# Loads, keys, value sums and vector orders moved at the start of an attention and experts kernel

**Trace summary.** One profiled execution on the slowest core, in us unless ns is written; L12 is line 12 of the kernel. 1 busy time (PEld: TensorE's weight loads), 2 busy tenths in 40 slices (PEclk: granted clock), 3 DMA queues, 4 the chain that ended last, 5 costly groups with the idle time before them and its releaser, 6 DMA issues.

```text
span 684.6 us, 14484 instructions
## 1 busy us (share of the span) xinstructions
PE 667.7 (98%) x5749; PEld 570.5 (83%) x5749; DVE 324.7 (47%) x652; ACT 175.9 (26%) x310; POOL 196.3 (29%) x246
## 2 busy tenths in 40 slices
PE   7689999999999999999999999999999999999997
PEld 5588999999988888888888888888888887888886
DVE  6868687775221323333231513232655455645454
ACT  3231111111331112411112311214432234323231
POOL 7997675763340002600003500005400004300000
PEclk9999999999999999999999999999999999999999
DMA  8775555451540000310001400002300002001001
GB/s 248 194 257 177 179 148 150 120 147 36 191 133 1 0 0 23 125 36 0 0 0 46 138 0 0 0 0 73 111 1 0 0 0 92 1 0 46 30 16 46
DMA packets 26255, 47.33 MB, mean 69 GB/s; under 512 B 4145, under 2 KB 15586, under 8 KB 26082
## 3 DMA queue, kind: packets, MB, share of 16 engines
q1 hardware_dynamic: 25970, 46.30, 22.1%
q10 hardware_dynamic: 240, 0.39, 0.2%
HBM read 43.12 MB, written 2.38 MB: 66 GB/s over the span
## 4 chain that ended last, share of the span: by engine, by line
PE 88%; POOL 4%; issue 2%; DVE 2%; DMA 2%; ACT 1%; SPq 0%; POOLq 0%; DVEq 0%
PE psW L898 10%; PE psW L899 10%; PE psW L900 10%; PE psYH L899 8%; PE psYH L900 8%; PE psYH L898 8%; PE psAB L899 6%; PE psAB L900 6%; PE psAB L898 6%; PE psH L899 4%; PE psH L900 4%; PE psH L898 4%; POOL w_lo L443 2%; PE psAB L934 2%; PE psYH L968 1%
## 5 line engine op out<-in xcount | busy, mean ns | idle before, releaser
L443 POOL TENSOR_TENSOR w_lo<-raw,w_hi 128x768 fp32r<-128x768 f32 x48 | 90.3, 1896 | 349.3 <-ACT w_hi L783 349.3
L898 PE MATMUL psW<-h_hi,w_hi 128*128 128x512 f32 (+1 forms) x384 | 136.6, 356 | 0.5 <-DVE h_lo L751 0.4
L900 PE MATMUL psW<-h_hi,w_lo 128*128 128x512 f32 (+1 forms) x384 | 134.1, 349 | 0.0
L899 PE MATMUL psW<-h_lo,w_hi 128*128 128x512 f32 (+1 forms) x384 | 134.1, 349 | 0.0
L898 PEld LDWEIGHTS psW<-h_hi,w_hi 128*128 128x128 f32 x384 | 72.5, 189 | 12.6 <-issue 0.9
L900 PEld LDWEIGHTS psW<-h_hi,w_lo 128*128 128x128 f32 x384 | 72.6, 189 | 9.3
L899 PEld LDWEIGHTS psW<-h_lo,w_hi 128*128 128x128 f32 x384 | 72.6, 189 | 9.2
L708 DVE SCALAR_TENSOR_TENSOR h_lo<-psAB,h_hi 128x512 fp32r<-128x512 f32 x36 | 24.9, 692 | 101.3 <-ACT h_hi L805 101.3
L900 PE MATMUL psAB<-x,w_lo 128*128 x180 | 70.0, 389 | 0.0
L898 PE MATMUL psAB<-x,w_hi 128*128 x180 | 70.0, 389 | 0.0
L899 PE MATMUL psAB<-x,w_hi 128*128 x180 | 70.0, 389 | 0.0
(11 more groups left out here) (127 smaller groups left out, 1089.2 us busy)
## 6 DMA issues: line engine op xcount, KB each, us to landing
raw<-in_w_units SPq DMA_DIRECT2D x48, 384.0 KB, 3.0
arena<-in_rows SPq DMA_DIRECT2D x19, 288.0 KB, 2.9
arena<-in_v_l SPq DMA_DIRECT2D x20, 240.0 KB, 3.6
arena<-p_scratch SPq DMA_DIRECT2D x1, 2304.0 KB, 10.1
out<-acc SPq DMA_DIRECT2D x9, 256.0 KB, 2.1
arena<-in_k_t SPq DMA_DIRECT2D x20, 112.0 KB, 2.3
arena<-in_r_t SPq DMA_DIRECT2D x20, 112.0 KB, 3.1
arena<-in_rows SPq DMA_DIRECT2D x38, 48.0 KB, 3.0
```

Of the source, the lines that this page charges most:

```text
L443: nc.gpsimd.tensor_tensor(w_lo[:, f, :], raw[:, f % RAW, :], w_hi[:, f, :].bitcast(F32), ALU.subtract).then_inc(w_done, 1)
L898: pe.matmul(o, a_hi, b_hi, start=start, stop=False, skip_group_check=True)
L899: pe.matmul(o, a_hi, b_lo, start=False, stop=False, skip_group_check=True)
L900: return pe.matmul(o, a_lo, b_hi, start=False, stop=stop, skip_group_check=True)
```

**Timings so far.**

| | before |
|---|---|
| median of 3 runs | 687.6 us (686.35 to 690.24) |
| the profiled execution, its own time | 686.53 us |
| its span | 684.6 us |
| PE busy | 667.7 us (98%) |
| DVE, ACT, POOL busy | 324.7, 175.9, 196.3 us |
| PE busy in 0-10, 10-20, 20-30, 30-40 us | 6.64, 8.37, 7.19, 7.79 us |
| PE busy in 40-50, 50-60, 60-70 us | 10.00, 8.80, 9.08 us |
| POOL busy in 10-20, 20-30, 30-40, 40-50, 50-60 us | 7.42, 8.88, 10.00, 9.86, 9.71 us |
| PE busy in 70-200 us | 129.2 of 130 us |

**Task.**

```python
def _attn_ref(r, k, v, w, u):              # B, H, S, D = 2, 8, 768, 48
    state = np.zeros((B, H, D, D), dtype=np.float32)
    for t in range(S):
        kt, vt, rt = (k[:, :, t], v[:, :, t], r[:, :, t])
        cur = np.einsum('bhd,bhe->bhde', u[None] * kt, vt)
        y[:, :, t] = np.einsum('bhd,bhde->bhe', rt, state + cur)
        state = w[None, :, :, None] * state + np.einsum('bhd,bhe->bhde', kt, vt)

def _moe_ref(x, domain_probs, w1, w2):     # x 1536 x 384, 4 experts, F = 1024
    p = domain_probs / (domain_probs.sum(-1, keepdims=True) + 1e-09)
    for e in range(E):
        h = np.maximum(x @ w1[e], 0.0)
        out += p[:, e:e + 1] * (h @ w2[e])

def _moe2_ref(x, w_in, w_out):             # 384 -> 2048 -> 384
    h = x @ w_in
    g = np.where(h > 0.0, h, alpha * (np.exp(np.minimum(h, 0.0)) - 1.0))
    return (g @ w_out).astype(np.float32)
```

**Modification.**

- SyncE: the transposed r and k of a unit come in one transfer; the second parts of unit 0's rows move from ACT's queue to SyncE's; the rows of units 5, 6 and 7 are issued ahead of weights 2 to 7, and the load of unit 8's r and k stands ahead of weights 6 and 7.
- POOL: keys for states are made one unit ahead, the two halves of the values are added on POOL from unit 1 on (before: from unit 6), and three of the eight splits (2, 4, 6) come one unit later.
- PE: from unit 1 on a local product is one transpose of the sum instead of two products; the second product with the row u stands ahead of the transposes.
- DVE and ACT: the dots of units 1, 4 and 5 and some levels have other places; one block of padding is zeroed before the tables.

```diff
-ADDED_BY_PE = 6
+ADDED_BY_PE = 1
 WHI_AT = [2, 3, 3, 4, 4, 5, 5, 6]
-WLO_UNIT = [3, 4, 4, 5, 5, 6, 6, 7]
+WLO_UNIT = [3, 4, 5, 5, 6, 6, 7, 7]
...
@@ -336,8 +337,7 @@
                 if old is not None:
                     sp.wait_ge(qk_done, old + 1)
                     sp.wait_ge(r0_done, old + 1)
-                sp.dma_start(kT[b], k_t[v]).then_inc(rk_in[b], 16)
-                sp.dma_start(rT[b], r_t[v]).then_inc(rk_in[b], 16)
+                sp.dma_start(rkT[b], rk_t[v]).then_inc(rk_in[b], 16)
...
@@ -364,6 +364,8 @@
 
             sp.dma_start(wc[:, :], w_t).then_inc(w_in, 16)
             load_rk(0)
+            for to, rows in nat_parts(0)[1:]:
+                sp.dma_start(to, rows).then_inc(nat_in[0], 16)
             sp.dma_start(un_row, u_row).then_inc(un_in, 16)
             sp.dma_start(ident[:, :], ident_in).then_inc(ident_got, 16)
             load_rk(1)
@@ -386,37 +388,42 @@
             move_tails(0, (1,), range(KT))
             move_tails(0, (0,), [KT - 1])
             load_rk(5)
+            load_nat(5)
             sp.wait_ge(xlo_done, 2)
             move_tails(0, (0,), [0])
             load_weights(2)
             sp.wait_ge(xlo_done, 3)
             move_tails(0, (0,), [1])
-            load_nat(5)
             load_weights(3)
             load_vl(4)
+            load_rk(6)
+            load_nat(6)
             load_vl(5)
-            load_rk(EARLY)
-            after = {6: [6], 7: [7], 9: [8, 9], 10: [10, 11]}
-            for k in range(4, NU):
-                if k >= EARLY:
-                    load_nat(k)
-                    if k + 1 < NU:
-                        load_rk(k + 1)
-                    load_vl(k)
-                if k % GP == 0 and k > GP:
+            load_vl(6)
+            load_rk(7)
+            load_nat(7)
+            load_vl(7)
+            sp.wait_ge(gateT_done, 1)
+            sp.dma_start(p_scratch, gateT).then_inc(p_stored, 16)
+            load_weights(4)
+            load_weights(5)
+            load_rk(8)
+            load_weights(6)
+            load_weights(7)
+            sp.wait_ge(p_stored, 16)
+            sp.wait_ge(o_mm, 2 * EARLY)
+            sp.dma_start(pb0[:, :], p_scratch[0:TOK // P, :].rearrange(
+                "(o r) t -> o (r t)", o=1).broadcast_to([P, TOK])).then_inc(pb0_in, 16)
+            for k in range(8, NU):
+                load_nat(k)
+                if k + 1 < NU:
+                    load_rk(k + 1)
+                load_vl(k)
+                if k % GP == 0:
                     move_tail(k // GP - 1)
-                for f in after.get(k, []):
-                    load_weights(f)
-                if k == 4:
-                    sp.wait_ge(gateT_done, 1)
-                    sp.dma_start(p_scratch, gateT).then_inc(p_stored, 16)
-                    load_weights(4)
-                    load_weights(5)
-                if k == 7:
-                    sp.wait_ge(p_stored, 16)
-                    sp.wait_ge(o_mm, 2 * EARLY)
-                    sp.dma_start(pb0[:, :], p_scratch[0:TOK // P, :].rearrange(
-                        "(o r) t -> o (r t)", o=1).broadcast_to([P, TOK])).then_inc(pb0_in, 16)
+                if k in (9, 10):
+                    load_weights(2 * k - 10)
+                    load_weights(2 * k - 9)
...
@@ -504,11 +511,15 @@
             values(0)
             wait(pool, pn_done, 1)
             keys_for_states(0)
+            wait(pool, nat_in[home(1)], 48 * loads(1))
+            keys_for_states(1)
             for v in range(1, NU):
                 products(v)
-                keys_for_states(v)
                 queries_for_states(v)
                 values(v)
+                if v + 1 < NU:
+                    wait(pool, nat_in[home(v + 1)], 48 * loads(v + 1))
+                    keys_for_states(v + 1)
                 for f in range(U8):
                     if WLO_UNIT[f] == v:
                         split(0, f)
...
@@ -554,6 +565,7 @@
                     dve.wait_ge(b_mm, u)
                 else:
                     dve.wait_ge(lmask_got, 16)
+                    dve.wait_ge(zeroed, 1)
                 nc.vector.tensor_tensor(am[:, :, :], psAB[:, :, 0:LW], lmask[:, :].unsqueeze(1).broadcast_to(
                     [P, 2, LW]), ALU.mult).then_inc(am_done, 1)
 
...
@@ -645,6 +657,7 @@
                 if u == 0:
                     level(1, 3)
                     level(1, 4)
+                    dots(1)
                 state(u, 0)
                 if u:
                     level(u + 1, 3)
@@ -652,7 +665,8 @@
                 if u:
                     level(u + 1, 4)
                 state(u, 2)
-                dots(u + 1)
+                if 0 < u < LAG - 1:
+                    dots(u + 1)
                 state(u, 3)
                 if gating:
                     gate_sum()
@@ -665,9 +679,10 @@
                 evacuate(u)
                 if gating:
                     gate_shares()
-                level(u + 2, 2)
-            level(LAG + 1, 3)
-            level(LAG + 1, 4)
+                if u < LAG - 1:
+                    level(u + 2, 2)
+                else:
+                    dots(LAG)
             for u in range(LAG, KS):
                 j = 2 * (u - LAG)
                 if LAG < u <= NU:
@@ -675,6 +690,14 @@
                 if u < NU:
                     mask(u)
                     states(u)
+                if u == LAG:
+                    low_step(j)
+                    dots(u + 1)
+                    for l in range(2, NL):
+                        level(u + 1, l)
+                    levels(u + 2)
+                    low_step(j + 1)
+                    continue
                 t, r = divmod(u - LAG - 1, GP)
                 if t >= 0 and r == GP - 1:
...
-            for to, rows in nat_parts(0):
-                act.dma_start(to, rows).then_inc(nat_in[0], 16)
+            def zero_rows(b, p):
+                to = nat[b][p:p + HS, K_BEFORE:, :].rearrange("p a s -> p (a s)")
+                return to.rearrange("p (i n) -> p i n", n=P)
+
+            act.wait_ge(warm, 1)
+            to, rows = nat_parts(0)[0]
+            act.dma_start(to, rows).then_inc(nat_in[0], 16)
+            nc.scalar.copy(zero_rows(FRONT, 0), am[0:HS, 0, 0:P].unsqueeze(
+                1).broadcast_to([HS, 2 * CW // P, P])).then_inc(zeroed, 1)
...
             act.wait_ge(un_mm, 1)
-            nc.scalar.copy(un[:, 0, :], psH2[1][:, 0:D2]).then_inc(un_done, 1)
+            nc.scalar.copy(un[:, 0, :], psW2[1][:, 0:D2]).then_inc(un_done, 1)
...
             nc.scalar.copy(un[:, 1:, :].rearrange("p i d -> p (i d)"), psH2[1][:, D2:GP * D2]).then_inc(un_done, 1)
-            for b in range(FRONT, EARLY):
-                for p in range(0, P, SC):
-                    zeros = nat[b][p:p + HS, K_BEFORE:, :].rearrange("p a s -> p (a s)")
-                    nc.scalar.mul(zeros.rearrange("p (i n) -> p i n", n=P),
-                                  ident[p:p + HS, :].unsqueeze(1).broadcast_to([HS, 2 * CW // P, P]), 0.0).then_inc(
-                                      zeroed, 1)
+            for b, p in list(itertools.product(range(FRONT, EARLY), range(0, P, SC)))[1:]:
+                nc.scalar.mul(zero_rows(b, p), ident[p:p + HS, :].unsqueeze(1).broadcast_to([HS, 2 * CW // P, P]),
+                              0.0).then_inc(zeroed, 1)
...
@@ -1035,14 +1062,14 @@
                 clear(bank, at, 2 * D)
             pe.wait_ge(un_in, 16)
             pe.wait_ge(ones_done, 1)
-            pe.matmul(psH2[1][:, 0:D2], ones, un_row[:, 0:D2], start=True, stop=True).then_inc(un_mm, 1)
+            pe.matmul(psW2[1][:, 0:D2], ones, un_row[:, 0:D2], start=True, stop=True).then_inc(un_mm, 1)
+            pe.matmul(psH2[1][:, D2:GP * D2], ones, un_row[:, D2:], start=True, stop=True,
+                      skip_group_check=True).then_inc(un_mm, 1)
             pe.wait_ge(ident_got, 16)
             pe.wait_ge(pr2_done, 2)
             for g in range(GP):
                 mm = pe.transpose(psW2[0][:, g * P:g * P + DP], pr2[:, g, :], ident[0:DP, 0:DP])
             mm.then_inc(tr_mm, 1)
-            pe.matmul(psH2[1][:, D2:GP * D2], ones, un_row[:, D2:], start=True, stop=True,
-                      skip_group_check=True).then_inc(un_mm, 1)
             scores(0)
             for u in range(KS):
                 j = 2 * (u - LAG)
@@ -1065,6 +1092,7 @@
                     local(2 * u + 1)
                     if u == 0:
                         pe.wait_ge(pn_done, 1)
+                        pe.wait_ge(un_done, 1)
                         update(0)
                     elif LAG <= u < NU - 1:
                         update(u + 1)
...
     arrays = {
-        "r_t": channels(r), "k_t": channels(k),
+        "rk_t": np.concatenate([channels(r), channels(k)], axis=2),
```

More of the change, by code:

```diff
@@ L1 @@
 from contextlib import ExitStack
+import itertools
 import concourse.bass as bass
@@ L100, in before, with build @@
     return None if v < EARLY else v - 2 if v >= EARLY + 2 else v - EARLY
```

(9 more changed lines are left out.)

**After the run.** The kernel now needs 1.1% more time.

| | before | after |
|---|---|---|
| median of 7 runs | 688.09 us (686.35 to 690.24) | 694.47 us (692.82 to 699.52) |
| ratio | | 1.0111, 95% interval 1.0087 to 1.0135 |
| the profiled execution, and its span | 686.53 us, 684.6 us | 692.82 us, 690.9 us |
| PE busy | 667.7 us | 668.7 us |
| POOL busy | 196.3 us | 199.5 us |

The change makes the kernel slower by 1.1%. The forecast was 686.1 us. PE is busy for 1 us longer than before, although it has 3 us less to compute, since some of its work ran at the lower clock; the other 5 us of the longer span are waiting.

What follows compares the result with a forecast made beforehand. TensorE (PE) was taken to bound nearly the whole kernel, idle about 12 us of the first 66. Terms -1.2 - 0.9 + 0.6 gave about -1.5 us: 686.1 us, between 682.6 and 689.6.

Steps and rivals of the forecast that it cites:

- The keys a unit ahead: POOL makes keys one unit earlier, ending PE's 3.0 us of key waits, in three pieces of about 1 us.
- The product of u off the path to the first scores: On PE, the row product of u leaves the path to the first scores, giving about 1.1 us.
- Transposes instead of products: On PE in units 1 to 5, two single transposes replace four pairs of passes: 0.6 us a unit, 3 us in all.
- POOL would win back up to the 3.6 us in which it waited for the dots: POOL's 4 us of added work is offset by at most 3.6 us of waits for DVE's dots; eighth w_lo near 56.
- Weights 6 late: Weights 6 queue behind a load awaiting unit 6's queries, near 42 us; ScalarE may delay unit 5's evacuation 1 to 2 us.
- the strongest way to slower: Late weights 6 stall ScalarE, then PE, 3 us or more in units 5 and 6; 691.5 us; slower by over 0.5%: 0.16.
- 0.60 us for each of five more sums on POOL: POOL adds values in five more units at 0.60 us each plus a 0.1 us wait, part of 4 us added cost.

**Why the prediction was wrong.**

The forecast was 1.5 us faster (686.1 us); the kernel became 1.1% slower.

- **Main cause.** Two moves in the order of a queue. DVE makes the dots of unit 4 behind the evacuation of unit 3, so POOL stands idle for 3.12 us, its second weight split is late and PE waits 3.39 us. SyncE issues weights 6 and 7 behind a load that waits for the queries of unit 6, so ScalarE stands idle for 3.87 us ahead of the evacuation of unit 5 and PE waits 3.22 us. The ratio to the kernel before is 1.0111 (1.0087 to 1.0135). With the weights put ahead alone it was 1.0067 (1.0047 to 1.0086), with the dots put back alone 1.0072 (1.0041 to 1.0103), with both 1.0041 (1.0015 to 1.0067; 690.5 us): 0.70 points of 1.11. The first and the last interval do not meet that of the changed kernel, the one in the middle does.
- **The keys a unit ahead (3 us of waits to end).** Right: no wait of PE for keys is left in the first 80 us.
- **The product of u off the path to the first scores (1.1 us).** Right: the first scores start 1.37 us earlier.
- **Transposes instead of products (0.6 us a unit).** Right in size: 0.98 us became 0.31 in unit 5.
- **POOL would win back up to the 3.6 us in which it waited for the dots, so the eighth split stays near 56 us.** This is the step that failed. I took the new places of the dots as an improvement in every unit; the diff moves those of unit 1 ahead and those of unit 4 back, behind an evacuation that ended at 30.8. POOL waited 4.8 us for dots in the first 75 us, not less than 3.6, and the eighth split ended at 61.25. Where PE was to have gained up to 1.2 us by hidden step 7, which needs this split, it was 4.8 us behind.
- **Weights 6 late, at a cost of 1 to 2 us for ScalarE, 0.6 us in the sum.** The mechanism was right and the size wrong. I had the queries of unit 6 near 42 us; they ended at 46.2, since POOL ran behind its wait for the dots almost without a gap, and the weights took 4.2 us to come. PE's wait was 3.22 us. The wait for the dots made the queries late, but explains little of this stall: with the dots alone put back the queries ended at 43.6, ScalarE was still idle for 3.39 us and PE for 2.73. With the weights alone put ahead PE's wait there was 1.31 us, for the split. A stall of PE of 3 us or more from late weights stood in the prediction only as the strongest way to slower.
- **0.60 us for each of five more sums on POOL.** The price of one was right. But in the kernel before, with nothing else changed, the sums cost 0.39% (690.7 us), and I had set them off in full against waits that POOL would lose.
- **The granted clock.** The sum had none. It was 0.50, the lower of its two levels (1.2 and 2.4 GHz), from about 24 to 30 and 34 to 41 us in the kernel after: it fell at the end of a stop of PE of 3.28 us, and again within the wait of 3.39 us for the split. The Trainium skill, in "TensorE: Matmul & The Clock Gate", section "What's actually happening", names these two levels and a gate that follows how busy PE has been. This trace agrees, with 0.50 and 1.00 the only steady values. What the lower clock cost in the whole is not resolved. The passes of hidden step 1 start 0.21 us apart at 0.50, and 0.12 us apart at 1.00 in the kernel before. Overwritten products of PE, added ahead of the transposes, lifted the mean clock from 0.988 to 0.995 in the kernel before with the sums on POOL and from 0.986 to 0.993 in the kernel with both orders mended, but neither became measurably faster. Either the clock matters little there, where PE also waits for other engines, or the products take the time that it gives back.

What stays open: with both orders mended the kernel is still 0.41% slower (0.15 to 0.67) than the kernel before. The sums alone cost as much in the kernel before, but taken out of the mended kernel they gave nothing (1.0056), and neither the order of the loads (1.0056), nor the place of the splits (1.0060), nor a fuller PE (1.0059) gave it back. The intervals of these ratios overlap; differences under 2 us between them are not resolved. Two candidates are left, and neither is shown. One is the longer chain on POOL: with the sums alone moved in the kernel before, its last split was 2.2 us later. That the sums taken out gave nothing speaks against it as the whole. The other is a stop of PE near 140 us, long after the splits. Between the dots of units 19 and 20 each of the seven altered kernels in which PE has transposes and no added products, the changed one among them, falls 1.7 to 3.3 us further behind the kernel before (2.0 us in the changed kernel, 1.7 with both orders mended and 1.7 with the sums alone moved), around a stop for which the profile shows no reason.

**What to carry to other kernels.**

Before counting what a reordering frees, go through the new order of every in-order queue and ask for each moved item what the item now ahead of it waits for: here two items stood behind such a wait, PE lost over 3 us at each, and that was nearly two thirds of the loss. Work moved from one nearly full engine to another can cost more than the giver saves: the sums alone, moved from PE to POOL, made the kernel before slower by 0.39%. Take dates for a chain from the changed order, since one late link moves every later one. When a profile names one releaser of a wait, look at which of the things waited for really ended last: with both orders mended it named a split for 3.0 us that were a wait for an evacuation.

**What the runs showed of the hardware.**

PE stops for 0.3 to 3.3 us in the middle of runs of small products, with no releaser in the profile ("issue"). The later stops come at nearly the same instructions in kernels of one PE program: with the transposes and no added products, one of 1.5 to 1.8 us in the scores between 139 and 144 us in all seven kernels profiled, where the kernel before had one of 0.49 us in the scores near 130, and the two kernels with the overwritten products had one of 1.15 and 1.42 us in a weight product near 125. Two of them, PE's timeline in the kernel after and in the kernel before with the sums on POOL alone:

```profile
143.34 0.35 PE L961 MATMUL psAB<-arena 48*64 48x64 f32 x9 [1.77 <-issue]
```

```profile
141.69 0.35 PE L934 MATMUL psAB<-arena 48*64 48x64 f32 x9 [1.49 <-issue]
```

In three of the seven the clock also fell to 0.50 for 3 to 4 us around or behind this stop. Between the dots of units 19 and 20 these three lost 2.8 to 3.3 us on the kernel before, the other four 1.7 to 2.0: about 1 us more, in a stretch where PE has no other wait. Each kernel has one profile, and what ends such a stop is not shown.

The mean granted clock separates the kernels better than their times do: 0.997 in the 83 executions of the kernel before that ran beside the experiments, and 0.986 to 0.988 in those of each of the seven mended or partly changed kernels without overwritten products. In the seven executions of the changed kernel itself it was 0.976, with 0.932 in the lowest.
